# Expert results computed one tile later, with separately awaited first and second weights

## What was changed

In the body of a tile, TensorE now forms the hidden rows of tile j, then the results of tile j - 1, then all eight transposes of tile j in a row; the results of the last tile are formed behind the loop. The first tile's hidden rows and transposes stand ahead of the loop. The two weight buffers become one tensor, and the matmuls address it with a parity held in a register, in place of a branch with two bodies. GpSimd loads an expert's first weights when the last hidden rows that use the buffer are done, splits them, and only then issues and splits its second weights, when the last results are done; both halves have their own counts and waits. The stores lie one tile further back. The first chunk of the gated unit is transposed by columns into three banks, ahead of the last results, and the twelve transposes of the identity there are gone. The routing counts at least one tile for each expert.

```diff
@@ -75,12 +75,14 @@
         W_high, W_low, W_raw, par_at = [], [], [], []
         W1N, WN = DC * F1, DC * F1 + FC1 * DM
+
+        weights_at = at
+        (W_both,), at = region(weights_at, ("W_both", [P, 2, 2 * WN], F32R))
         for p in range(2):
-            par_at.append(at)
-            got, at = region(at, (f"W_high{p}", [P, WN], F32R), (f"W_low{p}", [P, WN], F32R))
-            W_high.append(got[0])
-            W_low.append(got[1])
-            W_raw.append(region(at - 4 * WN, (f"W_raw{p}", [P, WN], F32))[0][0])
+            par_at.append(weights_at + 8 * WN * p)
+            W_high.append(W_both[:, p, 0:WN])
+            W_low.append(W_both[:, p, WN:2 * WN])
+            W_raw.append(region(par_at[p] + 4 * WN, (f"W_raw{p}", [P, WN], F32))[0][0])
         def w1_of(t):
             return t[:, 0:W1N].rearrange("p (c n) -> p c n", n=F1)
...
@@ -187,7 +189,9 @@
         QUARTERS, T_BANK = 4, (4, 5, 0, 1)
         QW = F1 // QUARTERS
-        FIRST_BANK = (4, 5, 6, 1)
+        FIRST_BANK = (2, 3, 6)
+
+        FIRST_STEP = (1,) * (DC - 1) + (B - DC + 1,)
         s_w = sem("s_w")
         s_setup = sem("s_setup")
         s_emb = sem("s_emb")
...
@@ -376,8 +383,13 @@
                 wait_alone(sp, s_xp, j + 1)
                 load_rows(row)
                 e = sp.value_load(te_i[0:1, bass.ds(j, 1)], min_val=0, max_val=E)
-                wait_alone(sp, s_we, e + 1)
+                wait_alone(sp, s_we, 2 * e + 1)
                 sp.sem_inc(s_go, 1)
+
+            def second_weights(j):
+                e = sp.value_load(te_i[0:1, bass.ds(j, 1)], min_val=0, max_val=E)
+                wait_alone(sp, s_we, 2 * e + 2)
+                sp.sem_inc(s_go2, 1)
             def store(j):
...
@@ -410,14 +423,18 @@
             total = all_tiles(sp)
             sp.wait_ge(s_crow, 1)
             next_tile(0)
-            with sp.Fori(1, B + E + 4) as j:
+            next_tile(1)
+            second_weights(0)
+            with sp.Fori(2, B + E + 5) as j:
                 tile(j, None)
             first_chunk()
-            with sp.Fori(B + E + 4, NT) as j:
+            with sp.Fori(B + E + 5, NT) as j:
                 tile(j, None)
             with sp.Fori(NT, ST - 1) as j:
                 with sp.If(j < total):
                     tile(j, None)
+            second_weights(total - 1)
+            store(total - 2)
             store(total - 1)
             wait_alone(sp, s_ys, 16 * total + 32)
             with sp.Fori(1, CH) as c:
...
@@ -463,31 +480,33 @@
             constant(pool.affine_select(out=mask16[:, :], in_=mask16[:, :], compare_op=ALU.is_gt, fill=0.0,
                                         base=0, pattern=[[1, P]], channel_multiplier=-1))
+
+            pool.wait_ge(s_pool0, 13)
+            constant(pool.memset(kv128[:, 0:1], -1.0))
+
             rounded = (1, 2, 3)
-            def split_pieces(k, before, pieces, loaded, whole):
-
-
-
-
-                for m, (src, raw, high, _) in enumerate(pieces):
+            def split_pieces(k, before, pieces, loaded, whole, at=0):
+
+                pieces = list(enumerate(pieces, at))
+                for m, (src, raw, high, _) in pieces:
                     pool.dma_start(raw, src).then_inc(loaded[m], 16)
                     if m in rounded:
                         pool.dma_start(high, src).then_inc(loaded[m], 16)
-                n = len(pieces) * (k + before)
-                for m, (_, raw, high, low) in enumerate(pieces):
+                n = PIECES * (k + before) + at
+                for m, (_, raw, high, low) in pieces:
                     if m in rounded:
                         wait_alone(pool, loaded[m], 32 * (k + 1))
                     else:
                         wait_alone(pool, loaded[m], 16 * (k + 1))
                         pool.tensor_copy(high, raw).then_inc(s_wh, 1)
-                        wait_alone(pool, s_wh, (len(pieces) - len(rounded)) * (k + before)
-                                   + [i for i in range(len(pieces)) if i not in rounded].index(m) + 1)
+                        wait_alone(pool, s_wh, (PIECES - len(rounded)) * (k + before)
+                                   + [i for i in range(PIECES) if i not in rounded].index(m) + 1)
                     pool.tensor_tensor(low, raw, high, ALU.subtract).then_inc(s_wl, 1)
                 wait_alone(pool, s_wl, n + len(pieces))
                 pool.sem_inc(whole, 1)
-            def split_expert(e, par):
+            def split_expert(e, par, done):
                 one = bass.ds(e, 1)
                 rows = w1[one, :, :].rearrange("a (c p) n -> p (a c) n", p=P)
                 hid = w2[one, :, :].rearrange("a (c p) n -> p (a c) n", p=P)
...
@@ -497,7 +516,12 @@
                     got.append((rows[:, a:b, :], R1[:, a:b, :], W1H[par][:, a:b, :], W1L[par][:, a:b, :]))
                 for a, b in ((0, FC1 // 2), (FC1 // 2, FC1)):
                     got.append((hid[:, a:b, :], R2[:, a:b, :], W2H[par][:, a:b, :], W2L[par][:, a:b, :]))
-                split_pieces(e - 2, 0, got, s_wi, s_we)
+
+
+                wait_alone(pool, s_h, 2 * done)
+                split_pieces(e - 2, 0, got[:2], s_wi, s_we)
+                wait_alone(pool, s_ym, done + 1)
+                split_pieces(e - 2, 0, got[2:], s_wi, s_we, 2)
 
             def decayed_k(b, done):
...
@@ -567,11 +591,11 @@
                     in_=mt[:, t, :], in_offset=None).then_inc(s_meta, 16)
             with pool.Fori(0, E // 2 - 1) as ep:
                 for i in range(2):
-                    done = pool.value_load(tb_i[0:1, bass.ds(2 * ep + i + 1, 1)], min_val=0, max_val=ST)
-                    wait_alone(pool, s_ym, done + 1)
-                    split_expert(2 * ep + i + 2, i)
+                    done = pool.value_load(tb_i[0:1, bass.ds(2 * ep + i + 1, 1)], min_val=1, max_val=ST)
+                    split_expert(2 * ep + i + 2, i, done)
             done = pool.value_load(tb_i[0:1, E - 1:E], min_val=0, max_val=ST)
             wait_alone(pool, s_ym, done + 1)
+            pool.sem_inc(s_even, 1)
             wo_v = w_out.rearrange("(c p) n -> p c n", p=P)
             split_pieces(0, E - 2, [(wo_v[:, a:a + 3, :], WO_raw[:, a:a + 3, :], WOH[:, a:a + 3, :],
                               WOL[:, a:a + 3, :]) for a in range(0, FC2, 3)], s_woi, s_wo)
...
@@ -668,21 +692,28 @@
                 act.wait_ge(s_xp, j + 1)
                 act.copy(XTH[:, :, :], cut(bank[6], DC, P)).then_inc(s_xh, 1)
-            rows_high(0)
-
-            def tile(j, piece):
+            def hidden_high(j):
                 for k in range(QUARTERS):
                     act.wait_ge(s_ht, QUARTERS * j + k + 1)
                     act.copy(hTH[:, 2 * k:2 * k + 2, :], cut(bank[T_BANK[k]], 2, P)).then_inc(s_hh, 1)
-                    if k == 1:
-                        rows_high(j + 1)
+
+            def results(j):
+                wait_alone(act, s_ym, j + 2)
+                wait_alone(act, s_ys, 16 * j + 16)
+                act.copy(y_out[:, bass.ds(j % 2, 1), :], bank[7][:, 0:DM].unsqueeze(1)).then_inc(s_yo, 1)
+
+            rows_high(0)
+            rows_high(1)
+            hidden_high(0)
+
+            def tile(j, piece):
+                rows_high(j + 1)
                 if piece is not None:
                     act.wait_ge(s_gur, 32)
                     cols = bass.ds(GU_N // GU_SLICES * piece, GU_N // GU_SLICES)
                     act.copy(GU_high[:, cols], GU_raw[:, cols]).then_inc(s_guh, 1)
-                act.wait_ge(s_ym, j + 2)
-                act.wait_ge(s_ys, 16 * j + 16)
-                act.copy(y_out[:, bass.ds(j % 2, 1), :], bank[7][:, 0:DM].unsqueeze(1)).then_inc(s_yo, 1)
+                results(j - 1)
+                hidden_high(j)
             def squares(c, b):
                 wait_alone(act, s_sf, B * c + b + 1)
...
@@ -702,10 +733,13 @@
                 for b in range(B):
                     squares(0, b)
-            expert_tiles(act, tile, {NT - 3: first_squares, NT - 2: lambda: roots(0)})
-            act.wait_ge(s_we, E)
-            for b in range(B):
-                high_rows(0, b, FIRST_BANK[b])
+            total = expert_tiles(act, tile, {NT - 3: first_squares, NT - 2: lambda: roots(0)}, 1)
+
+            act.wait_ge(s_even, 1)
+            for d in range(DC):
+                act.wait_ge(s_ft, 1 + sum(FIRST_STEP[:d + 1]))
+                act.copy(XFH[:, d, :], bank[FIRST_BANK[d]][:, :]).then_inc(s_fh, FIRST_STEP[d])
+            results(total - 1)
             def chunk(c, more):
                 for f in range(FC2):
...
@@ -911,6 +945,7 @@
             dve.wait_ge(s_rc, 4 * CH)
             link(dve.tensor_tensor(cnt8[:, :], base[:, :], ereg[:, :], ALU.subtract))
+            dve.wait_ge(s_pool0, 17)
             link(dve.tensor_tensor(tmp3[:, :, :], cnt8[:, :].unsqueeze(2).to_broadcast([P, E, NT]),
                                    kv128[:, :].unsqueeze(1).to_broadcast([P, E, NT]), ALU.is_gt))
             link(dve.tensor_reduce(ntl[:, :], tmp3[:, :, :], AX.X, ALU.add))
...
```

(150 more changed lines are left out.)

## The program it belongs to

```python
# attention, for each of 768 steps (batch 4, 8 heads, head dimension 48)
cur = einsum('bhd,bhe->bhde', u * kt, vt)
y[:, :, t] = einsum('bhd,bhde->bhe', rt, state + cur)
state = w * state + einsum('bhd,bhe->bhde', kt, vt)
# experts: x is 3072 x 384, w1 is 8 x 384 x 1024, w2 is 8 x 1024 x 384
logits = normed(x) @ normed(expert_emb).T / tau
expert_idx, gate_w = argmax(logits), its softmax weight
for e in range(8):
    h = maximum(x[mask] @ w1[e], 0)
    out[mask] = gate_w * (h @ w2[e])
# gated unit: w_gate and w_val are 384 x 1536, w_out is 1536 x 384
xn = x / sqrt(mean(x * x) + 1e-6) * rms_g
out = (silu(xn @ w_gate) * (xn @ w_val)) @ w_out
```

## Where the time went without the edit

| | |
|---|---|
| time, median of 3 runs | 913.67 us (913.5 to 914.16) |
| profiled execution, its own time | 915.17 us |
| span of the profiled execution | 913.6 us |
| TensorE (PE) busy | 893.3 us, 98% |
| VectorE (DVE) busy | 444.1 us, 49% |
| GpSimd (POOL) busy | 317.1 us, 35% |
| ScalarE (ACT) busy | 277.4 us, 30% |
| mean granted TensorE clock | 0.993 |
| one VectorE pass for the maximum (L992, 256 columns), mean | 0.420 us, 108 of them |

### One profiled run, no edit

One profiled execution on the slowest core, in us unless ns is written; L12 is line 12 of the kernel. 1 busy time (PEld: TensorE's weight loads), 2 busy tenths in 40 slices (PEclk: granted clock), 3 DMA queues, 4 the chain that ended last, 5 costly groups with the idle time before them and its releaser, 6 DMA issues.

```text
span 913.6 us, 15689 instructions
## 1 busy us (share of the span) xinstructions
PE 893.3 (98%) x5332; PEld 801.9 (88%) x5333; DVE 444.1 (49%) x902; ACT 277.4 (30%) x571; POOL 317.1 (35%) x280
## 2 busy tenths in 40 slices
PE   7999999999999999999999999999999999999996
PEld 6899999888888888888888988998898898899886
DVE  6588788753555553645446136315504613622430
ACT  3333233222232332343343134224215314312320
POOL 6478888757665553866300000010010010000001
PEclk9799999999999999999999999999999999999999
DMA  8575454264675473885300001000000100000000
GB/s 305 186 277 183 151 183 150 103 243 103 236 275 190 160 267 107 296 278 170 103 31 36 18 17 34 9 26 0 34 34 0 35 26 9 0 16 20 1 8 27
DMA packets 41262, 99.29 MB, mean 109 GB/s; under 512 B 5832, under 2 KB 23504, under 8 KB 41232
## 3 DMA queue, kind: packets, MB, share of 16 engines
q0 software_dynamic: 19184, 52.92, 16.5%
q1 hardware_dynamic: 19872, 42.84, 14.1%
q10 hardware_dynamic: 2176, 3.15, 1.0%
HBM read 82.55 MB, written 16.34 MB: 108 GB/s over the span
## 4 chain that ended last, share of the span: by engine, by line
PE 47%; issue 42%; DVE 3%; DMA 3%; POOL 3%; SPq 1%; ACT 1%; DVEq 0%; POOLq 0%; ACTq 0%
PE bank L1245 12%; PE bank L1093 6%; PE bank L1094 6%; PE bank L1095 6%; PE bank L1199 4%; PE bank L1196 3%; PE bank L1252 3%; POOL out L584 3%; PE bank L1177 2%; DMA W_raw<-in_moe_w 2%; PE bank L1190 2%; PE bank L1136 1%; PE bank L1119 1%; DMA xr<-x_sorted 1%; PE bank L1222 1%
## 5 line engine op out<-in xcount | busy, mean ns | idle before, releaser
L584 POOL DMA_INDIRECT out<-Ob,tok_u x24 | 23.2, 965 | 442.3 <-ACT Ob L729 442.3
L1093 PE MATMUL bank<-XFH,GU_high 128*128 128x512 f32 x396 | 154.0, 389 | 0.0
L1094 PE MATMUL bank<-XFL,GU_high 128*128 128x512 f32 x396 | 154.0, 389 | 0.0
L1095 PE MATMUL bank<-XFH,GU_low 128*128 128x512 f32 x396 | 154.0, 389 | 0.0
L1065 DVE TENSOR_TENSOR tt<-bank,hf 128x512 f32<-128x512 f32 x72 | 49.8, 691 | 146.2 <-ACT hf L715 146.2
L1093 PE MATMUL bank<-WOH,HTH 128*128 128x384 f32 x288 | 98.2, 341 | 0.0
L1095 PE MATMUL bank<-WOH,HTL 128*128 128x384 f32 x288 | 96.5, 335 | 0.0
L1094 PE MATMUL bank<-WOL,HTH 128*128 128x384 f32 x288 | 96.3, 334 | 0.0
L717 ACT CAST HTH<-hf 128x512 fp32r<-128x512 f32 x72 | 44.7, 621 | 155.7 <-DVE hf L1071 155.7
L486 POOL TENSOR_TENSOR W_low<-W_raw,W_high 128x1536 fp32r<-128x1536 f32 (+2 forms) x24 | 84.4, 3524 | 18.7 <-DMA W_high<-in_moe_w 17.4
L1095 PEld LDWEIGHTS bank<-XFH,GU_low 128*128 128x128 f32 x396 | 74.3, 188 | 15.4
(11 more groups left out here) (219 smaller groups left out, 1768.4 us busy)
## 6 DMA issues: line engine op xcount, KB each, us to landing
tok<-in_rkv SPq DMA_DIRECT2D x26, 576.0 KB, 4.1
W_raw<-in_moe_w POOLq DMA_DIRECT2D x12, 768.0 KB, 12.0
W_high<-in_moe_w POOLq DMA_DIRECT2D x12, 768.0 KB, 13.9
Rt<-in_r_t SPq DMA_DIRECT2D x26, 256.0 KB, 4.3
W_raw<-in_moe_w POOLq DMA_DIRECT2D x6, 1024.0 KB, 7.4
W_high<-in_moe_w POOLq DMA_DIRECT2D x6, 1024.0 KB, 9.6
xr<-x_sorted SPq DMA_DIRECT2D x28, 192.0 KB, 4.9
y_sorted<-y_out SPq DMA_DIRECT2D x27, 192.0 KB, 4.0
```

The source lines that it names most:

```text
L584: pool.indirect_dma_start(out=out, out_offset=bass.IndirectOffsetOnAxis(ap=tok_u[:, row_tile:row_tile + 1], axis=0), in_=Ob[:, t % 2, :], ...
L1093: pe.matmul(dst, lh, rh, start=first, stop=False)
L1094: pe.matmul(dst, lh, rl, start=False, stop=False)
L1095: return pe.matmul(dst, ll, rh, start=False, stop=last)
```

## On the chip

Change in run time: +0.41%.

The changed kernel takes 918.62 us (median of 8 runs, 914.71 to 919.62) where the kernel before takes 914.16 us in the same comparison. The ratio is 1.0041 with a 95% interval of 1.0028 to 1.0055: slower by 0.4%. The ratios in this document lie close to the ratio of the means of all runs (here 917.89 to 914.07 us), so they count the longer runs in, as a median does not. The profiled execution, 918.62 us with a span of 917.0 us, is the median one; that of the kernel before (915.17 us) was one of its longest, so the traces are compared by stretches.

A forecast was written before the change was run, and what follows sets the result against it. TensorE was taken to bound the expert stage already. The terms -1.3 - 1.2 + 0.8 gave -1.7 us, about -2.2 us with short waits hidden: 911.5 us, between 908.0 and 917.0.

The forecast's parts named there:

- Transposes in a row: Expert stage, each tile: merging the transposes saves about 0.05 us a tile, 1.3 us over 27 tiles.
- End of the stage: End of the expert stage: the twelve transposes of the identity go, saving 1.24 us.
- the idle time before: End of the expert stage: 1.32 us idle put down to issue, from leaving the loop, expected to stay.
- Filling of the stage: Start of the expert stage: tile 1's hidden rows wait for their low part with no results meanwhile, costing 0.8 us.
- the two VectorE passes: Start of the expert stage: two passes of 0.42 us each, making up the estimated 0.8 us of filling.
- Weights in two loads: Expert weights in two consecutive loads: over three tiles per expert on average, each part's deadline later; no wait expected.
- Register addresses, the named danger of 923 us: TensorE's sequencer slower than its products: 10 ns more for each of 42 products in 27 tiles; slower overall, chance 0.20.

## Review

### Why the prediction was wrong

The kernel was forecast at 911.5 us, faster by about 2.2 us; it took 918.62 us, slower by 0.41% (0.28 to 0.55%). The gains came, one smaller and one larger than forecast. The costs were missed: the forecast gave 0.8 us for filling the stage, which took 6.2 us, and nothing for what the later second weights do to VectorE.

**Main cause.** The lag moved two pieces of work to where they meet other work. First, while the stage fills there are no results between the transposes of the second tile's rows and the need for the third tile's rows. The load of these rows had 8.33 us in flight, beside the 4.6 MB load of the gated unit's weights. TensorE stood 2.38 us for it, then 0.68 us that the profile puts down to issue (no other engine or transfer), then formed ten products at 0.32 instead of 0.18 us (1.4 us) with the granted clock at 0.50. Second, the later second weights moved GpSimd's last subtractions onto VectorE's norm of the gated unit's first chunk. They held it up, so that a tile's maximum, its transposes and the next tile came late; that tile took 11.64 us in place of 9.65 us.

**What shows it.** With the large load cut into six pieces alone, the ratio to the kernel before fell from 1.0041 to 1.0022 (1.0001 to 1.0043); with the norm moved one tile earlier alone it was 1.0037 (1.0021 to 1.0053); with both 1.0014 (1.0005 to 1.0023). Only the fall with both is clear of the intervals: by the middle values it takes away about two thirds of the loss, (0.0041 - 0.0014) / 0.0041, and only with both did no run of the changed kernel take 919 us or more. The single shares are less certain, since their intervals overlap. In the kernel before, moving the same load behind six small scatters left the time as it was (ratio 1.0007, 0.9997 to 1.0017); the earlier norm and the six pieces were not tried there. In the changed kernel that same move took the stop for the third tile's rows from 2.38 to 0.36 us, but not the time: 917.92 us.

**The sum from the two traces.** From the first hidden product to the first product of the gated unit the changed kernel is 4.1 us slower. The filling costs 6.2 us and the held norm 2.0 us. Against this stand 1.8 us at the end of the stage, 0.6 us over all tiles, and 1.7 us for two longer tiles of the kernel before (10.51 and 10.49 us) that the changed one does not have.

**Transposes in a row, forecast -1.3 us: right in direction, about half the size.** A tile without a wait took 9.653 in place of 9.675 us on average, 0.6 us over 27 tiles.

**End of the stage, forecast -1.2 us: right, and larger.** The twelve transposes of the identity went, and the idle time before, which was forecast to stay, fell from 1.32 to 0.85 us; together 1.8 us.

**Filling of the stage, forecast +0.8 us: the term that was mis-sized.** From the first hidden product to that of the third tile the changed kernel took 21.27 us (187.78 to 209.05). Two tiles of 9.65 us without one tile's results, 24 products 0.177 us apart, make 15.06 us. The filling cost 6.2 us. The forecast counted the two VectorE passes on the way of the second tile and did not ask what the third tile's rows need. The row for that load stood on the page of the kernel before, 192 KB with a median of 4.9 us to landing, and its trace gave a median of 7.6 us around the large load. There the next need was a tile of 9.7 us away; here hidden rows of 4.2 us alone stood in between. Where these rows came in time, with the load in pieces and the norm early, the same stretch took 16.21 us, so filling then cost 1.2 us.

That TensorE did stand 0.81 us ahead of the second tile, as forecast, is luck. VectorE's low part had ended 0.66 us before the product (193.68 and 194.34 us). The wait ended with a permission from SyncE, which SyncE gives after it has issued the next rows' load and read the tile's expert.

**Weights in two loads, forecast as no wait: right for TensorE, and incomplete.** No wait for weights shows in TensorE's rows. But the same split also says when GpSimd works. In the kernel before its last subtraction of expert weights ended at 417.4 us and the norm products began at 421.75 us; in the changed one a subtraction ran from 424.28 to 427.79 us and the products began at 424.33 us. One product of 0.61 us took 3.88 us. In the kernel before VectorE had 0.74 us to spare between the norm and the next maximum; in the changed one the maximum followed without a gap.

**Register addresses, the named danger of 923 us: not so.** Hidden products stood 0.233 us apart and results 0.177 us apart in both kernels. Something else does cost time: after late rows the kernel before went on within 0.31 us (348.69 to 349.00), the changed one in 1.23 us (201.17 to 202.40), 0.68 us of it idle. At that place the changed program loads the parity from memory and waits for the permission for second weights; which of the two it is was not tried.

**What is open.** With both edits the kernel is still 0.14% slower than before. Waits of 0.8 us for the second tile's permission to start, and of about 0.5 us for rows now and then with 0.6 us behind them, are in its trace, but they were not taken away one by one. Nor is it settled what makes single loads of rows slow: with the large load issued later, the third tile's rows still took 6.29 us, and with TensorE kept busy in the first wait the next rows took 10.79 us, most of it after the large load's traffic had ended. The runs of 920 us and more left no trace but one.

### What to carry to other kernels

A lag of one tile needs a look at the first two tiles by themselves: each load must land in the time that is left when the moved work is missing, beside whatever else is in flight then. Here hidden rows of 4.2 us had to cover a load of 8.33 us. Moving when a buffer is refilled also moves the GpSimd work that follows the load, so look at what VectorE does at that time. And when one fix brings a group of times down but leaves a second group, take the profile of the second group before judging the fix.

### What the runs showed of the hardware

In these traces a VectorE operation that reads only SBUF and meets a long GpSimd subtraction does not slow down a little; it ends about when the subtraction ends. A product of 0.61 us (128x384, two operands in SBUF) took 3.88 us beside a subtraction of 3.51 us, and one over four columns, 0.16 us otherwise, took 3.41 us. The Trainium skill, SBUF — State Buffer, section "Who interferes with whom", says that a VectorE instruction with two SBUF inputs contends with a GpSimd instruction that reads SBUF, and that the port pair they share is an exclusive lock; these traces agree, with 3.88 us for 0.61 us. VectorE's subtractions with one operand in PSUM were not held: four took 1.42 us beside a GpSimd subtraction (408.84 us, in the run with both edits) as they did elsewhere.

After TensorE had stood for 2.38 and 0.68 us, its granted clock was at the lower level (0.50) from 203.4 to 206.6 us, and products of 384 columns stood 0.32 us apart. With 22 transposes in place of the first wait they stood 0.18 us apart at once, at a granted clock of 1.00 and with transfers of 422 GB/s beside them; the slow stretch came from the stop, not from the traffic beside it. That alone saved no time, because the next tile's rows were then the late ones.
